# Attention, routed experts and a second feed-forward on one core: a two-pass form for short row tiles, and on-chip rounding of one expert's weights

### Which function is being tuned?

```python
x = attention(q, k, v)                    # local window of 16 + block summaries; x is 1536 tokens x 512
noisy = x @ w_gate + log1p(exp(x @ w_noise)) * noise
top2, top2_w = two largest of noisy, softmax over the two
for e in range(8):                        # 8 experts, w1[e] 512x1024, w2[e] 1024x512
    for k in range(2):
        mask = top2[:, k] == e
        h = np.maximum(x[mask] @ w1[e], 0.0)
        out[mask] += top2_w[mask, k, None] * (h @ w2[e])
h = out @ w_in                            # 512x2048
g = s * np.maximum(h, 0.0) ** 2 + b
result = g @ w_out                        # 2048x512
```

### Which lines change?

For positions 0 to 4 the last row tile has 64, 64, 48, 32 and 16 rows (at most `HALF` = 64). There `up_split` on VectorE writes the rest of these rows into h_hi, 64 columns behind their rounded values, with an instruction of its own, and `down` takes the 128 columns (rounded values, then rests) as one stationary operand against w_hi and against w_lo: two matmuls for three. The lower 64 partitions of the bank then hold the part of the rests, which `y_sum` on VectorE copies to SBUF and adds to the upper half; ScalarE's `y_copy` of that tile is gone. `y_sum(p)` waits for the expert's last `down`, and stands ahead of `gates_out`, `order_tokens` and `overflow_tables` in VectorE's order.

For the expert at position 1 only w_raw is loaded. ScalarE rounds its eight pieces (`round_second`), six of them ahead of `turned_head(1)`, and the subtraction is done by VectorE for four pieces and by GpSimd for four.

```diff
+PAIRED = [p for p in range(E) if 0 < HEADS[p] % P <= HALF]
...
+        y_lower = yraw[0:HALF, 0, 0:DM]
...
-        h_hi = moe.tensor("h_hi", [P, 2, FT, HEAD], F32R)
+        h_hi = moe.tensor("h_hi", [P, 2, FT, HEAD + HALF], F32R)
...
             e = pool.value_load(t_ord[0:1, 1:2], min_val=0, max_val=E - 1)
             pool.wait_ge(head.xb_in[1], 16)
-            load_weights(1, e, 1, w_source)
-            pool.wait_ge(pieces_split, PIECES)
-            split_weights(1, 1)
+            for k in range(PIECES):
+                load_raw(e, 1, w_source, k)
+            pool.wait_ge(pieces_split, PIECES + KD)
+            for k in range(KD, PIECES):
+                pool.wait_ge(early_hi, PIECES + k + 1)
+                pool.tensor_tensor(piece(w_lo, 1, k), piece(w_raw, 1, k), piece(w_hi, 1, k).bitcast(F32), ALU.subtract).then_inc(pieces_split, 1)
...
+            def round_second(k):                                    # ScalarE
+                act.wait_ge(raw_in[k], 16)
+                act.activation(piece(w_hi, 1, k), piece(w_raw, 1, k), ACT.Copy).then_inc(early_hi, 1)
+
             def first_head():
...
                 for i in range(KF):
                     up_split(head, KF + i, PART2, i)
+                    if i >= KD:
+                        round_second(i - KD)
+                round_second(4)
+                round_second(5)
                 turned_head(1)
-                for t, m in enumerate(row_tiles(PART2)):
-                    y_copy(head, 2 + t, 2 + t, m)
+                round_second(6)
+                round_second(7)
+                y_copy(head, 2, 2, P)
...
                 for t, m in enumerate(row_tiles(HEADS[p])):
-                    y_copy(head, tiles_before(p) + t, t, m)
+                    if m > HALF:
+                        y_copy(head, tiles_before(p) + t, t, m)
...
             def up_split(sg, n, rows, i, hi=h_hi, lo=h_lo):         # VectorE
                 dve.wait_ge(sg.hhi_ready, n + 1)
                 at = i // FT % 2
+                last = rows % P
+                if sg is head and 0 < last <= HALF:
+                    rows -= last
+                    dve.scalar_tensor_tensor(out=hi[:, at, i % FT, rows + HALF:rows + HALF + last], in0=ps[:, i % FT, rows:rows + last], scalar=0.0,
+                                             in1=hi[:, at, i % FT, rows:rows + last].bitcast(F32), op0=ALU.max, op1=ALU.subtract)
                 dve.scalar_tensor_tensor(out=lo[:, at, i % FT, 0:rows], ...
...
+            def y_sum(p, m):
+                n = tiles_before(p + 1)
+                dve.wait_ge(head.y_done, n)
+                dve.tensor_copy(y_lower[0:m, :], ps[HALF:HALF + m, 5, :]).then_inc(y_moved, 1)
+                dve.wait_ge(y_moved, paired_before(p) + 1)
+                dve.wait_ge(head.y_read, n)
+                dve.tensor_tensor(ysb[0:m, 3, :], ps[0:m, 5, :], y_lower[0:m, :], ALU.add).then_inc(head.y_read, 1)
+
             def do_head(p):
...
                 if p + 1 < E:
                     turned_head(p + 1)
+                if p in PAIRED:
+                    y_sum(p, HEADS[p] % P)
                 if p == 1:
                     gates_out()
                 if p == 2:
                     order_tokens()
                 if p == 3:
                     overflow_tables()
...
+            def split_second(k):
+                dve.wait_ge(early_hi, PIECES + k + 1)
+                dve.tensor_tensor(piece(w_lo, 1, k), piece(w_raw, 1, k), piece(w_hi, 1, k).bitcast(F32), ALU.subtract).then_inc(pieces_split, 1)
+
             def second_part():
...
                     up_split(head, KF + i, PART2, i)
+                    if i > KD:
+                        split_second(i - KD - 1)
+                split_second(3)
                 turned_head(1)
+                y_sum(0, PART2 % P)
...
             def down(...):                                          # TensorE
...
                         cols = bass.ds(slot + (W2AT + (g * FT + f) * DM), DM)
+                        if sg is head and m <= HALF:
+                            both = hid_hi[:, g % 2, f, t * P:(t + 1) * P]
+                            pe.matmul(ps[:, bank + t, :], both, w_hi[:, cols], start=(g == 0 and f == 0), stop=False, skip_group_check=True)
+                            mm = pe.matmul(ps[:, bank + t, :], both, w_lo[:, cols], start=False,
+                                           stop=(g == HGROUPS - 1 and f == FT - 1), skip_group_check=True)
+                            continue
                         toks = slice(t * P, t * P + m)
                         mm = three_passes(...)
```

More of the change, by code:

```diff
@@ L102, in tiles_before, with paired_before @@
     return sum(len(row_tiles(rows)) for rows in HEADS[:p])
+def paired_before(p):
+    return sum(i < p for i in PAIRED)
 def units_before(p):
@@ L240, in bass_program @@
         x_lo = moe.tensor("x_lo", [P, KD, HEAD], F32R)
-        h_hi = moe.tensor("h_hi", [P, 2, FT, HEAD], F32R)
+        h_hi = moe.tensor("h_hi", [P, 2, FT, HEAD + HALF], F32R)
+        assert moe.at <= top.at + XB_BYTES + HOLE_BYTES + 3 * FG * CHUNK * 4
         moe = Place(top.at + XB_BYTES + HOLE_BYTES + 3 * FG * CHUNK * 4)
@@ L302, in bass_program, with __init__ @@
         class Signals:
-            def __init__(self, tag):
-                self.xb_in = [sem(f"{tag}_xb_in{t}") for t in range(4)]
+            def __init__(self, tag, tiles):
+                self.xb_in = [sem(f"{tag}_xb_in{t}") for t in range(tiles)]
                 self.xb_turned, self.xhi_ready, self.xlo_ready = (sem(f"{tag}_xb_turned"), sem(f"{tag}_xhi_ready"),
@@ L311, in __init__ @@
                 self.y_done, self.y_read, self.y_stored = sem(f"{tag}_y_done"), sem(f"{tag}_y_read"), sem(f"{tag}_y_stored")
-        head, over = Signals("head"), Signals("over")
+        head, over = Signals("head", 4), Signals("over", len(row_tiles(SHORT)))
+        y_moved = sem("y_moved")
         over_raw_in, over_whi, over_wlo, over_done = (sem("over_raw_in"), sem("over_whi"), sem("over_wlo"), sem("over_done"))
@@ L550, in split_piece @@
                 pool.wait_ge(raw_in[k], 16 * p)
-                pool.wait_ge(hi_in[k], 16 * p)
+                pool.wait_ge(hi_in[k], 16 * p - 16)
                 pool.tensor_tensor(piece(w_lo, slot, k), piece(w_raw, slot, k), piece(w_hi, slot, k).bitcast(F32), ALU.subtract).then_inc(pieces_split, 1)
@@ L1461, in split_ffn @@
                     dve.wait_ge(raw_first[k], 32)
-                    dve.wait_ge(hi_in[k], 16 * E)
+                    dve.wait_ge(hi_in[k], 16 * (E - 1))
                 else:
```

### Where does the old version spend its time?

The page is one execution under the profiler, slowest core; times in us unless marked ns, Lnnn a source line. Parts: engine busy times, 40 slices in busy tenths (PEclk is TensorE's granted clock), DMA queues, the critical chain, the costliest instruction groups (busy, mean ns, idle before and its releaser), DMA issues.

```text
span 688.1 us, 10450 instructions
## 1 busy us (share of the span) xinstructions
PE 672.8 (98%) x4048; PEld 557.1 (81%) x4050; DVE 263.5 (38%) x574; ACT 213.3 (31%) x498; POOL 307.6 (45%) x278
## 2 busy tenths in 40 slices
PE   7999989999999999999999999999999999999998
PEld 3575778888788888888998888888888888888886
DVE  6676776241321214221121155843515235052230
ACT  3775863221221212122121213321324113151231
POOL 1635525768998385888899545102040020200000
PEclk9999989999999999999999999999999999999999
DMA  8998323799989393985969597902020020100001
GB/s 241 283 274 277 125 104 159 268 397 362 364 301 348 127 393 138 332 290 176 402 238 397 196 409 262 383 3 61 1 99 24 1 62 0 62 0 1 1 0 62
DMA packets 53129, 131.15 MB, mean 191 GB/s; under 512 B 6950, under 2 KB 8230, under 8 KB 53078
## 3 DMA queue, kind: packets, MB, share of 16 engines
q0 software_dynamic: 28080, 82.62, 33.8%
q1 hardware_dynamic: 24998, 47.83, 21.3%
HBM read 104.23 MB, written 25.41 MB: 188 GB/s over the span
## 4 chain that ended last, share of the span: by engine, by line
PE 90%; DMA 4%; SPq 2%; issue 1%; POOL 1%; ACT 1%; DVE 0%; ACTq 0%
PE ps L382 27%; PE ps L383 27%; PE ps L384 27%; DMA wg<-in_w_gate_dram 2%; PE ps L1694 2%; PE ps L1628 1%; PE ps L1553 1%; PE ps L1645 1%; SPq L345 1%; DMA xb<-x_sorted 1%; PE ps L1603 1%; POOL x_sorted L585 1%; DMA x_sorted<-x_sb,pos_i 1%; PE ps L1911 1%; PE ps L1548 1%
## 5 line engine op out<-in xcount | busy, mean ns | idle before, releaser
L552 POOL TENSOR_TENSOR w_lo<-w_raw,w_hi 128x1024 fp32r<-128x1024 f32 x56 | 134.4, 2415 | 20.1 <-DMA w_hi<-in_w_pieces_dram 18.4
L1051 DVE SCALAR_TENSOR_TENSOR h_lo<-ps,h_hi 128x192 fp32r<-128x192 f32 (+7 forms) x64 | 35.1, 548 | 192.7 <-ACT h_hi L745 192.7
L382 PE MATMUL ps<-w_hi,h_hi 128*128 128x512 f32 (+2 forms) x216 | 86.8, 402 | 0.0
L382 PE MATMUL ps<-x_hi,w_hi 128*128 128x192 f32 (+7 forms) x256 | 85.8, 335 | 0.0
L384 PE MATMUL ps<-x_hi,w_lo 128*128 128x192 f32 (+7 forms) x256 | 85.7, 335 | 0.0
L383 PE MATMUL ps<-x_lo,w_hi 128*128 128x192 f32 (+7 forms) x256 | 85.6, 334 | 0.0
L745 ACT ACTIVATE h_hi<-ps 128x192 fp32r<-128x192 f32 (+7 forms) x64 | 31.0, 484 | 175.5 <-PE ps L384 175.5
L384 PE MATMUL ps<-w_hi,h_lo 128*128 128x512 f32 (+2 forms) x216 | 84.7, 392 | 0.0
L383 PE MATMUL ps<-w_lo,h_hi 128*128 128x512 f32 (+2 forms) x216 | 84.6, 392 | 0.0
L1475 DVE SCALAR_TENSOR_TENSOR sqr<-relu,sbb 128x512 f32<-128x512 f32 x48 | 36.2, 754 | 113.0 <-ACT relu L916 112.2
L383 PE MATMUL ps<-y_lo,w_hi 128*128 128x512 f32 (+1 forms) x200 | 76.1, 381 | 0.0
(11 more groups left out here) (235 smaller groups left out, 1115.9 us busy)
## 6 DMA issues: line engine op xcount, KB each, us to landing
w_raw<-in_w_pieces_dram POOLq DMA_DIRECT2D x56, 512.0 KB, 14.4
w_hi<-in_w_pieces_dram POOLq DMA_DIRECT2D x56, 512.0 KB, 15.2
x_sorted<-zrow SPq DMA_DIRECT2D x7, 896.0 KB, 14.4
xb<-x_sorted SPq DMA_DIRECT2D x22, 256.0 KB, 7.1
y_sorted<-ysb SPq DMA_DIRECT2D x22, 256.0 KB, 2.0
w_raw<-in_w_pieces_dram SPq DMA_DIRECT2D x8, 512.0 KB, 6.4
w_hi<-in_w_in_dram POOLq DMA_DIRECT2D x8, 512.0 KB, 7.2
w_raw<-in_w_in_dram SPq DMA_DIRECT2D x8, 512.0 KB, 8.4
```

The source lines that it names most:

```text
L382: pe.matmul(acc, l_hi, r_hi, start=start, stop=False, skip_group_check=True)
L552: pool.tensor_tensor(piece(w_lo, slot, k), piece(w_raw, slot, k), piece(w_hi, slot, k).bitcast(F32), ALU.subtract).then_inc(pieces_split, 1)
L1051: dve.scalar_tensor_tensor(out=lo[:, at, i % FT, 0:rows], in0=ps[:, i % FT, 0:rows], scalar=0.0, in1=hi[:, at, i % FT, 0:rows].bitcast(F32 ...
```

### What were the times without the change?

| | before |
|---|---|
| median of 3 runs | 687.7 us (684.88 to 688.75) |
| profiled execution, span | 688.1 us |
| TensorE busy | 672.8 us (98%), 4048 matmuls |
| VectorE busy | 263.5 us (38%) |
| ScalarE busy | 213.3 us (31%) |
| GpSimd busy | 307.6 us (45%) |
| DMA, mean over the span | 191 GB/s |
| chain that ended last | PE 90%, DMA 4% |

### Did it help?

The kernel now needs 0.67% more time.

The changed kernel takes 692.32 us (median of 8 runs, 689.05 to 697.43), the kernel before 687.31 us in the same comparison (median of 8). The ratio is 1.0067, with a 95% interval from 1.0043 to 1.0091: slower by about 4.6 us. The profiled execution of the changed kernel took 689.05 us, the fastest of its eight.

A forecast was written before the change was run, and what follows sets the result against it. TensorE, busy 98% of the span, was taken to bound the kernel. The terms -9.2 + 6.1 + 3 come near zero; with +0.7 for the clock the forecast was 688.3 us, range 683 to 692 us.

The forecast's parts named there:

- 40 matmuls of 0.23 us saved, -9.2 us: On five short tiles, one down matmul in three goes, 5 x 8 = 40, all on the path: -9.2 us.
- A wait of 6.1 us behind position 3: VectorE's tables after y_sum delay position 4's first h_lo; TensorE, with two up blocks to fill the time, stands about 6.1 us.
- VectorE's shorter jobs behind positions 1 and 2 fit under TensorE's work: Behind positions 1 and 2, VectorE's jobs of some 1 to 2.5 us were claimed to just fit.
- About 3 us of wait in the second part of position 0: Three ScalarE weight roundings of 1.05 us ahead of x_hi hold the bank TensorE's next transposes need: about +3 us.
- A slower clock after the long wait, +0.7 on average: Behind position 3, the long stand may lower TensorE's clock for a while, put at +0.7 us on average.
- The smaller traffic of the weights frees nothing on the path: The second expert's weights are loaded with less traffic, claimed to gain no time on the path.
- The likeliest case: Whole kernel within 0.5% of the time before, chance 0.58.

### Why the prediction named both waits and came out short

The forecast was no change beyond 0.5%, near 688.3 us. The kernel became slower by 0.67% (interval 0.43% to 0.91%). **The main cause is that VectorE makes the sum of the short tile, which waits for the end of an expert, ahead of 9 us of small table instructions that used to run under the last matmuls.** With that one order turned round, the work of the fifth expert (position 4), which comes behind it, took 39.36 us for 47.99, and the kernel 0.9876 of the time before (interval 0.9781 to 0.9972) instead of 1.0067. Of the 8.6 us, 6.1 are a wait of TensorE and 2.5 are matmuls at the lower clock behind it.

- *40 matmuls of 0.23 us saved, -9.2 us.* Right. With only the two-pass form left of the change, the stages took 7.5 us less, with 2.0 us of new waits in them, so 9.5 us of matmul time; the kernel took 680.49 us for 689.51 before.
- *A wait of 6.1 us behind position 3, the fourth expert (10.5 - 4.3, which is 6.2).* Right; it was 6.46. The sum's two instructions took 0.68 us each for the 0.6 taken, and the table instructions 9.0 us for 8.4.
- *VectorE's shorter jobs behind positions 1 and 2 fit under TensorE's work.* Right: no wait is there in the trace, and positions 1 to 3 took 6.03 us less.
- *About 3 us of wait in the second part of position 0 (the first expert's last 192 rows), from ScalarE's weight roundings ahead of x_hi, the rounded rows of the next expert.* It was 2.31 us. With the three roundings behind x_hi and, on VectorE, the last subtraction of weights behind x_lo the wait shrank to 0.6 us. The prediction named only the first of these two queues; VectorE was at its own subtractions until about 139.0 us and waited just 0.52 us more for x_hi, and what each queue does alone was not measured.
- *A slower clock after the long wait, +0.7 on average.* **This is the term that failed.** It was taken as a chance and for one wait; it came after both waits in the profile: sixteen matmuls 0.33 us apart for 0.18 (+2.4 us) and eight 0.43 apart for 0.23 (+1.6 us), 4.0 us in all where 0.7 was allowed. With the long wait filled by matmuls of zeros, position 4's stage was 2.52 us shorter though the data came no earlier. Sum by the profile: -9.5 + 6.46 + 2.31 + 4.0 is +3.3, and the stages show +3.45; the prediction had +0.6 and named 688.3 us.
- *The smaller traffic of the weights frees nothing on the path.* True against the kernel before, where the loads just kept up (w_lo, the rests of the weights, was ready at 148.09 us, and position 1 began at 148.24), but not beside the two-pass form: with the weights loaded as before, TensorE waited 1.5 us for w_lo at the start of position 1. Rounding on the chip removes that wait and pays 2.31 us of another and 1.6 us of clock; it made the second part of position 0 longer by 2.46 us (25.85 for 23.39).

So the time came out at the upper end of the range (683 to 692 us): the median lies 0.3 us above it, the ratio times the median before, 691.9 us, just inside. The likeliest case, no change beyond 0.5%, did not come.

What stays open: the medians differ by 5.0 us, the stages of the two profiles by 3.45. The profiled execution of the changed kernel had the highest granted clock of its eight (0.990; the others 0.973 to 0.985). The rest can lie in the code ahead of the stages: it is the same work in every kernel here, and took 119.54 to 124.52 us over the seven profiles, at granted clocks from 0.99 down to 0.95, while the last stage took 370.80 to 370.90 us in all of them. Or the other executions had more time at 1.2 GHz behind the two waits than the profiled one. No trace of them shows where.

### What carries over to other kernels?

An instruction that waits for the end of a stage is to stand behind everything that its engine could do under that stage, in an in-order engine's queue; look at what follows it, not at its own cost (here 1.4 us, with 9 us of other work behind it). Price a new idle time of TensorE as the wait plus the slow matmuls that may follow it: here 6.46 + 2.4 and 2.31 + 1.6 us. When a stage gets shorter, look at the loads that used to fit into it, and when work is moved off one wait, at who shares the engine or the port where it lands.

### What did the runs show of the hardware?

- Not only a wait of 6.46 us between matmuls was followed by a granted clock of 0.50, but also one of 2.31 us (0.50 from 142 to 145 us) and, with the roundings late, one of 2.46 us (0.50 from 154.5 to 157.5 us). Behind the long wait the matmuls were slow from the start. Behind the wait of 2.31 us TensorE took up work at 140.36 us at a clock of 1.00, and its matmuls started 0.43 us apart only from 142.04 on. The wait of 1.5 us at the start of position 1, with the weights loaded as before, was followed by a granted clock of 1.00.
- With bf16 matmuls of zeros in the wait of 6.46 us (26 issued, 25 in the record), 0.83 us of idle time was left and the clock stayed at 1.00.
- VectorE's instruction `tbh<-onehot,tb`, with both inputs in SBUF, took 0.36 us in the changed kernel, at 148.66 us, when GpSimd's subtractions had ended at 148.51, and 2.46 us with the roundings late, among GpSimd's subtractions of 2.4 us each. The Trainium skill, "SBUF — State Buffer", section "SBUF: two separate sides", calls the port pair that VectorE and GpSimd share an exclusive lock, held for a whole instruction, and counts VectorE instructions with two SBUF inputs among those that meet it; the trace agrees, the delay of 2.1 us being no longer than one subtraction. The row of the changed kernel's VectorE:

```profile
148.66 0.36 DVE L1357 TENSOR_TENSOR tbh<-onehot,tb 128x192 f32<-128x192 f32 x1
```
